# Attention groups loaded two ahead, weight units stored in two phases, and another order of additions in a fused attention and two-layer kernel

### What is the reference?

```python
# per chunk c of 32 queries; 4 batches, 8 heads, 768 positions, 64 wide, 8 memory keys
k_full = concat([mem_k, k[l_start:r_end]])          # 16 to the left, 8 to the right
a = exp(scale * q_c @ k_full.T - max); a = a / (sum(a) + 1e-9)
out[c] = a @ v_full
x = out as (3072, 512)
h = x @ w_in;  g = max(h, 0) + alpha * min(h, 0);  x = g @ w_out         # 512 -> 2048 -> 512
h = x @ w_in2; g = h * sigmoid(1.702 * h);         out = g @ w_out2      # 512 -> 2048 -> 512
```

### What does the change do?

Three edits are made.

1. **Attention groups.** A second load buffer `qkv_other` (4608 bytes per partition) is added beside `qkv_raw`, and all groups use the two in turn, with a semaphore each. `load_group(g)` waits until group g-2 has been split; the places of the loads in SP's queue and the semaphore values they wait for stay the same, and each fetches one group later than before.
2. **Weight units.** `pair_split` holds 4 blocks (its memory pays for the second load buffer). ACT writes hi of blocks 0 to 2 at step 5 (was 6), DVE lo at step 6 (was 7), ACT stores them (768 KB) at step 7; ACT writes hi of blocks 3 to 6 at step 9 (was 8) into the same memory after the first store has ended, DVE lo at step 10 (was 9), ACT stores them (1024 KB) at step 11.
3. **Additions of a span's totals.** The order is (1 += 0), (2 += 0) | (3 += 2), (5 += 2), (6 += 3) after `up 1` | (5 += 4), (4 += 3) after `up 2`. `copy_down(m, j)` waits only for the additions that read or write total j. SP stores totals 1 | 6, 5, 4 instead of 1 | 6, 4, 5, and at the end 1, 5, 4, 6 instead of 1, 4, 5, 6. In the last period `difference12` and `difference21` come after `add_down(10, 3)` and `add_down(10, 4)`; in the last down products two additions follow `down 2`, and one each `down 3`, `down 4` and `down 5` (before: one, one, three and none).

SP also waits for `head_taken` of all groups before `load_x(0)`, not after it. The rest of the diff renames and passes the buffers.

```diff
-        pair_split = at("pair_split", place["w_raw"], [P, PRODUCTS, 2, 2 * P], F32R)
+        pair_split = at("pair_split", place["w_raw"], [P, 4, 2, 2 * P], F32R)
+        qkv_other = at("qkv_other", place["pair_split"], [P, QKV])
-            def load_group(g):
-                sp.wait_ge(kv_lo_done, g)
-                sp.wait_ge(q_lo_done, g)
-                sp.dma_start(qkv_raw[:, :], qkv[g]).then_inc(qkv_loaded, DMA)
+            def load_group(g, h):
+                if not (isinstance(g, int) and g < 2):
+                    sp.wait_ge(kv_lo_done, g - 1)
+                    sp.wait_ge(q_lo_done, g - 1)
+                sp.dma_start(raw_of[h % 2][:, :], qkv[g]).then_inc(qkv_loaded[h % 2], DMA)
...
-                        if more or h + 1 < HEADS:
-                            load_group(HEADS * t + HEADS + h + 1)
+                        if more or h + 2 < HEADS:
+                            load_group(HEADS * t + HEADS + h + 2, h + 2)
...
-                        store_quad(m // PARTS - 1, 1, 6, 4)
-                        store_quad(m // PARTS - 1, 3, 4, 6)
-                        store_quad(m // PARTS - 1, 2, 5, 7)
+                        store_quad(m // PARTS - 1, 1)
+                        store_quad(m // PARTS - 1, 2)
+                        store_quad(m // PARTS - 1, 3)
...
+            def split_unit(u, first, last):
+                if first == 0:
+                    act.wait_ge(unit_loaded, DMA * (u + 1))
+                    act.wait_ge(unit_stored, ONE_FREE + 2 * DMA * u)
+                else:
+                    act.wait_ge(unit_summed, 4 * u + 4)
+                    act.wait_ge(unit_stored, ONE_FREE + 2 * DMA * u + DMA)
+                act.activation(pair_split[:, 0:last - first, 0, :], blocks[:, first + 1:last + 1, :],
+                               ACT.Copy).then_inc(unit_hi_done, 1)
+
+            def store_unit(u, first, last):
+                act.wait_ge(unit_lo_done, ONE_FREE + 2 * u + (1 if first == 0 else 2))
+                act.dma_start(pairs[u, first:last].rearrange("j p h n -> p j h n"),
+                              pair_split[:, 0:last - first, :, :].bitcast(F32)).then_inc(unit_stored, DMA)
+
+            def unit(u, step):
                 if step == 1:
                     load_unit(u)
-                if step == 6:
-                    act.wait_ge(unit_loaded, DMA * (u + 1))
-                    act.wait_ge(unit_stored, ONE_FREE + DMA * u)
-                    act.activation(pair_split[:, 0:3, 0, :], blocks[:, 1:4, :], ACT.Copy).then_inc(unit_hi_done, 1)
-                if step == 8:
-                    act.wait_ge(unit_summed, 4 * u + 4)
-                    act.activation(pair_split[:, 3:7, 0, :], blocks[:, 4:8, :], ACT.Copy).then_inc(unit_hi_done, 1)
+                if step == 5:
+                    split_unit(u, 0, 3)
+                if step == 7:
+                    store_unit(u, 0, 3)
+                if step == 9:
+                    split_unit(u, 3, 7)
                 if step == UNIT_EVERY + 1:
-                    store_unit(u)
+                    store_unit(u, 3, 7)
...
-                    act.wait_ge(y_mixed, 7 * (m // PARTS) - (5 if j == 0 else 0))
+                    act.wait_ge(y_mixed, mixed_count(m // PARTS - 1, [(2, 0), (1, 0), (5, 2), (4, 3), (4, 3), (5, 4),
+                                                                      (6, 3)][j]))
...
                         if n == PERIODS - 1 and j == 6:
                             combine(n)
-                            difference12(n)
-                            difference21(n)
...
                         if n == PERIODS - 1 and j == 3:
+                            difference12(n)
                             split_gs(2, g_mix[:, :, :], n)
                         if n == PERIODS - 1 and j == 4:
+                            difference21(n)
                             split_gs(3, g_sum[:, :, :], n)
...
                     if mixing and kind == "up" and j == 1:
-                        mix_at(m // PARTS - 1, 2)
-                        mix_at(m // PARTS - 1, 3)
+                        mix(span, 3, 2)
+                        mix(span, 5, 2)
+                        mix(span, 6, 3)
                     if mixing and kind == "up" and j == 2:
-                        mix_at(m // PARTS - 1, 4)
+                        mix(span, 5, 4)
+                        mix(span, 4, 3)
```

More of the change, by code:

```diff
@@ L239, in gs_pool_count, with mixed_count @@
             return 5 * n + ([0, 1, 4, 5, 6] if n == PERIODS - 1 else [0, 1, 6, 4, 5]).index(j) + 1
+        def mixed_count(span, pair):
+            order = [(1, 0), (2, 0), (3, 2), (5, 2), (6, 3), (5, 4), (4, 3)]
+            return 7 * span + order.index(pair) + 1
         def total_count(m, j, i):
@@ L299, in load_down, with store_quad @@
                 load_pair(down_ring, DOWN_RING, down_loaded, down_done, m, 1, j)
-            def store_quad(span, q, j, mixed):
+            def store_quad(span, q):
+                j, pair = [(1, (1, 0)), (6, (6, 3)), (5, (5, 4)), (4, (4, 3))][q]
                 rows, half = 2 * (q // 2), 2 * span + q % 2
@@ L304, in store_quad @@
                     if span < SPANS - 1 or q == 3:
-                        sp.wait_ge(y_mixed, 7 * span + mixed)
+                        sp.wait_ge(y_mixed, mixed_count(span, pair))
                     else:
@@ L337, in _ @@
             load_weights(EARLY)
-            load_group(HEADS)
+            load_group(HEADS, 0)
+            load_group(HEADS + 1, 1)
             tile(0, weights=True)
@@ L342, in _ @@
             tile(TILES - 2, more=False)
-            sp.wait_ge(unit_stored, ONE_FREE + DMA * UNITS)
+            sp.wait_ge(unit_stored, ONE_FREE + 2 * DMA * UNITS)
+            sp.wait_ge(head_taken, HEADS * TILES)
             load_x(0)
-            sp.wait_ge(head_taken, HEADS * TILES)
             for j in range(UP_RING):
@@ L559, in split_group_of_tile0 @@
             def split_group_of_tile0(h):
-                act.wait_ge(qkv_loaded_tile0[h % 2], DMA * (h // 2 + 1))
-                split_group(h, h, raw_of_tile0[h % 2])
+                act.wait_ge(qkv_loaded[h % 2], DMA * (h // 2 + 1))
+                split_group(h, h, raw_of[h % 2])
             split_group_of_tile0(0)
@@ L616, in tile @@
                 if attention:
-                    act.wait_ge(qkv_loaded, DMA * (HEADS * t + 1))
-                    split_group(g0, 0, qkv_raw)
+                    act.wait_ge(qkv_loaded[0], DMA * (HEADS // 2 * (t + 1) + 1))
+                    split_group(g0, 0, raw_of[0])
                 if last:
@@ L635, in tile @@
                         for h in splits(k):
-                            act.wait_ge(qkv_loaded, DMA * (HEADS * t + h + 1))
-                            split_group(g0 + h, h, qkv_raw)
+                            act.wait_ge(qkv_loaded[h % 2], DMA * (HEADS // 2 * (t + 1) + h // 2 + 1))
+                            split_group(g0 + h, h, raw_of[h % 2])
                     if first and kind == "up" and f + EARLY < FB:
@@ L644, in tile @@
                     for i, u in enumerate(units):
-                        split_unit(u, k - UNIT_EVERY * i)
+                        unit(u, k - UNIT_EVERY * i)
                 take_y(t)
@@ L823, in _ @@
             split_v_of_tile0(0)
[L824 removed]
+            split_q(0, 0, raw_of[0])
             dve.wait_ge(mask_ready, 2)
@@ L842, in split_xs, with split_unit, unit @@
                 dve.tensor_tensor(xs_lo[:, j], x_source(j), xs_hi[:, j], ALU.subtract).then_inc(xs_lo_done, 1)
-            def split_unit(u, step):
-                if step == 7:
-                    dve.wait_ge(unit_hi_done, 2 * u + 1)
-                    dve.tensor_tensor(pair_split[:, 0:3, 1, :], blocks[:, 1:4, :], pair_split[:, 0:3, 0, :],
-                                      ALU.subtract)
-                if step == 9:
-                    dve.wait_ge(unit_hi_done, 2 * u + 2)
-                    dve.tensor_tensor(pair_split[:, 3:7, 1, :], blocks[:, 4:8, :], pair_split[:, 3:7, 0, :],
-                                      ALU.subtract).then_inc(unit_lo_done, 1)
+            def split_unit(u, first, last):
+                dve.wait_ge(unit_hi_done, 2 * u + (1 if first == 0 else 2))
+                dve.tensor_tensor(pair_split[:, 0:last - first, 1, :], blocks[:, first + 1:last + 1, :],
+                                  pair_split[:, 0:last - first, 0, :], ALU.subtract).then_inc(unit_lo_done, 1)
+            def unit(u, step):
+                if step == 6:
+                    split_unit(u, 0, 3)
+                if step == UNIT_EVERY:
+                    split_unit(u, 3, 7)
             def tile(t, attention, first=False, units=()):
@@ L991, in _ @@
                 mixing = m > 0 and m % PARTS == 0
+                span = m // PARTS - 1
                 if 0 <= m < PERIODS - 1:
@@ L1009, in _ @@
                                 dve.wait_ge(y_added, total_count(m - 1, 6, 1))
-                                mix_at(m // PARTS - 1, 0)
```

(2 more changed lines are left out.)

97 lines of the change are left out of this document (43 added, 54 removed).

### Where does the old version spend its time?

How to read it: one execution, slowest core, us unless ns; L and a number is a source line. 1 busy time by engine, 2 the same in 40 slices (tenths; PEclk the granted TensorE clock), 3 DMA queues, 4 the chain that set the end, 5 groups by cost and what they waited for, 6 DMA issues and landing times. The chain is left out here.

```text
span 1231.5 us, 19185 instructions
## 1 busy us (share of the span) xinstructions
PE 1143.3 (93%) x6624; PEld 1041.4 (85%) x6624; DVE 886.2 (72%) x1233; ACT 566.1 (46%) x1230; POOL 609.6 (50%) x462
## 2 busy tenths in 40 slices
PE   5799999999899989999999999999997999979988
PEld 4789999999899889889999997887786877768866
DVE  7777577567577577575774627679986889887787
ACT  7565555455455455454554324533433344334330
POOL 6287355545454444552652515547534465544351
PEclk9799999999999999999999999999998999989998
DMA  5244143444443443443343216655576555547535
GB/s 186 100 154 160 66 154 136 142 135 135 142 152 118 153 143 116 162 149 111 116 169 139 80 45 239 204 190 179 181 264 203 183 203 171 180 148 253 190 118 171
DMA packets 83987, 192.02 MB, mean 156 GB/s; under 512 B 5568, under 2 KB 9664, under 8 KB 83904
## 3 DMA queue, kind: packets, MB, share of 16 engines
q1 hardware_dynamic: 67008, 153.12, 36.8%
q10 hardware_dynamic: 16896, 37.75, 9.1%
HBM read 148.91 MB, written 41.94 MB: 155 GB/s over the span
## 5 line engine op out<-in xcount | busy, mean ns | idle before, releaser
L470 POOL TENSOR_TENSOR gs_lo<-hidden,gs_hi 128x1024 fp32r<-128x1024 f32 x60 | 154.0, 2569 | 177.9 <-ACT gs_hi L670 177.9
L396 POOL TENSOR_TENSOR g_lo<-g_raw,g_hi 128x384 fp32r<-128x384 f32 x112 | 115.4, 1031 | 180.6 <-ACT g_hi L551 179.5
L1081 PE MATMUL p_h<-x_hi,w_hi 128*128 128x384 f32 x512 | 179.0, 350 | 5.4 <-DVE g_raw L802 4.2
L1097 PE MATMUL p_y<-g_hi,w_hi 128*128 128x384 f32 x512 | 176.6, 345 | 0.0
L1083 PE MATMUL p_h<-x_hi,w_lo 128*128 128x384 f32 x512 | 173.8, 339 | 0.0
L1082 PE MATMUL p_h<-x_lo,w_hi 128*128 128x384 f32 x512 | 173.6, 339 | 0.0
L1099 PE MATMUL p_y<-g_hi,w_lo 128*128 128x384 f32 x512 | 172.0, 336 | 0.0
L1098 PE MATMUL p_y<-g_lo,w_hi 128*128 128x384 f32 x512 | 171.8, 336 | 0.0
L551 ACT ACTIVATE g_hi<-g_raw 128x384 fp32r<-128x384 f32 x128 | 67.1, 524 | 219.4 <-DVE g_raw L802 219.2
L1107 PE MATMUL p_y<-gs_hi,down_ring 128*128 128x512 f32 x336 | 134.2, 399 | 22.0 <-ACT top L681 16.4
L1108 PE MATMUL p_y<-gs_lo,down_ring 128*128 128x512 f32 x336 | 133.1, 396 | 0.0
(11 more groups left out here) (140 smaller groups left out, 2896.4 us busy)
## 6 DMA issues: line engine op xcount, KB each, us to landing
up_ring<-pairs SPq DMA_DIRECT2D x84, 512.0 KB, 4.8
down_ring<-pairs SPq DMA_DIRECT2D x84, 512.0 KB, 3.9
qkv_raw<-qkv SPq DMA_DIRECT2D x60, 576.0 KB, 3.8
pairs<-pair_split ACTq DMA_DIRECT2D x16, 1792.0 KB, 7.8
w_raw<-weights SPq DMA_DIRECT2D x16, 512.0 KB, 4.5
w_raw<-halves ACTq DMA_DIRECT2D x16, 512.0 KB, 8.2
x<-y_out SPq DMA_DIRECT2D x32, 192.0 KB, 4.1
x_all<-x SPq DMA_DIRECT2D x3, 2048.0 KB, 8.4
```

Of the source, the lines that this page charges most:

```text
L396: pool.tensor_tensor(g_lo[:, f % GRING, :], g_raw[:, f % 2, :], g_hi[:, f % GRING, :], ALU.subtract).then_inc(g_lo_done, 1)
L470: pool.tensor_tensor(gs_lo[:, j], source, gs_hi[:, j], ALU.subtract).then_inc(gs_lo_pool, 1)
L1081: pe.matmul(o, w_hi[:, f, cols], x_hi[:, c, :], start=(c == 0), stop=False)
L1097: pe.matmul(o, w_hi[:, f, cols], g_hi[:, s, :], start=(f == 0), stop=False)
```

### How fast was the old version?

| | us |
|---|---|
| median of 3 runs (1232.71 to 1235.53) | 1233.11 |
| the profiled execution | 1233.27 |
| its span, first to last instruction | 1231.5 |
| PE busy in the span | 1143.3 (93%) |
| DVE, ACT, POOL busy | 886.2, 566.1, 609.6 |
| mean granted clock of PE | 0.982 of full |

### What did the forecast say?

PE was taken to lose time waiting: 28.4 us in tiles 1 to 6, 33.1 in the second stage. Tiles 1 to 6 -21, tile 0 -2 and the additions -16 make -39: 1233.3 to 1194.3 us, range 1186 to 1211.

### What happened to the run time?

New time over old: 0.9634, so faster.

Median of 4 runs: **1188.49 us** (1187.86 to 1191.13), against 1234.12 us (1232.71 to 1235.53, 4 runs) for the kernel before beside it. The ratio is 0.9634 [0.9614, 0.9654]: 45.6 us faster, where 39 were forecast. The profiled execution took 1188.75 us, with a span of 1187.1. PE is busy 1132.6 us of it (95%).

A forecast was written before the change was run, and what follows sets the result against it.

The forecast's parts named there:

- Part 3, -16: Second stage: reordered additions save 13.4 us at two span starts, 2.4 and 0.9 in the last period, less 0.7.
- The new stop at the span starts: PE's 7.80 us stop at each span start becomes one of 2.84 us at `up 4`, for DVE's `add_up`.
- a new stop as long as the one after which the clock stayed: Span starts: after the shorter stop PE's clock stays full, so the slow products' 1.5 and 2.0 us are saved too.
- two smaller ones: Last period: sign that the 4.9 us stop would become one near 2.5 us, or two smaller stops.
- The third addition's end: Span start: DVE's third addition, held behind a POOL instruction, ends at 932.3 us, exactly where it ended before.
- Tiles 1 to 6, -21: Tiles with weight units: score waits -9.6, `turn` waits -14.0, store wait +3.0, together -20.6, said as -21 us.
- Behind them go the score waits: Tiles 1 to 6: loads two ahead end ACT's load waits and with them PE's score waits, 9.6 us.
- The store wait, +3.0: Tiles 1 to 6: the second hi copy waits for the first store, charged 0.5 us in each of 6 tiles.
- Parts 1 and 2 each alone nearly free the `turn` waits: Tiles 1 to 6: loads two ahead or two-phase units each nearly end PE's x_raw waits; together all 14.0 us.
- Tile 0, -2: Tile without weight units: earlier loads save 2 us of PE's waits, bounds 0 and 3.9.
- The slower rival: Weight units: ACT's wait for the first store delays x_raw 16 times beyond 7.8 us; at 11 us, 1245; chance 0.03.
- the rival of the loads held up by other transfers: Group loads are issued earlier but held up by the transfers around them: 1216 us, chance 0.03.

The follow-up runs named there:

- e14: The changed kernel with the first store of each unit issued twice, the second hi copy waiting for both: 1191.29 us.
- e1: The kernel before with only the orders of the additions, of the stores of the totals and of the last period's differences changed: 1220.9 us.
- e3: The changed kernel with the edit of the additions undone, second load buffer and two-phase weight units kept: 1202.25 us.
- e2: The kernel before with only the weight units in two phases (moved copies and cut store), still one load buffer: 1204.39 us.
- e10: The kernel before with only the unit's store cut in two (blocks 0 to 2, then 3 to 6), copies at their old steps: 1212.57 us.
- e13: The kernel before with a unit's load issued ahead of the previous unit's store where both fall into one step: 1233.79 us.
- e12: The kernel before with group loads two ahead, second buffer in the memory of y_out, each tile's group 1 still one ahead: 1226.07 us.
- e11: The kernel before with only the units' hi and lo copies moved to other steps, one 1792 KB store as before: 1227.07 us.
- e5: The changed kernel with the first store of each unit issued four times, the second hi copy waiting for all: 1268.02 us.

### Why was the prediction right, and where not?

**The total**: 1188.5 against 1194.3, inside the forecast's own range. The two places were the right ones, and no rival took over. That it came within 6 us is in part luck: tiles 1 to 6 won 10 us more than forecast, and tile 0 took 5.6 us of that back in the profiled execution.

**Part 3, -16: right, with luck in the clock.** The rest of the span fell by 16.6 us. DVE's first instruction of `combine` in the last period divides it: it began at 1190.40 us before and 1149.12 after, so from the marker of tile 6 to it 526.4 us became 512.9, **-13.5** (the span starts and their later steps, forecast -12.7), and from it to the end 41.1 became 38.0, **-3.1** (forecast -3.3). The new stop at the span starts is 2.70 us (2.84 forecast) at the instruction named, and the clock stayed at full level here. That step of the working, a new stop as long as the one after which the clock stayed, is not safe: in e14 the clock fell after the same stops, and the rest of the span was 3.1 us longer. In the last period the sum is right by another way than told. The stops fell only from 4.9 to 4.5 us, since the steps to which the differences were moved stop PE 0.50 and 1.65 us; the working priced one shorter stop and named two smaller ones only as a sign to look for. From `combine` on, PE ran the same 123 matmuls, before and then after (PE's columns, then clock, DMA share, GB/s):

```profile
1190.40:1231.50 41.10, 30.94 (x123) 0.88 0.47 154
```

```profile
1149.12:1187.10 37.98, 28.59 (x123) 1.00 0.52 166
```

Of the 3.1 us, 2.35 are busy time of the same matmuls, mostly the clock, and 0.8 is waiting. In front of the old tiles (e1) and undone from the change (e3) the rest of the span measures part 3 at 16.3 and 16.0 us; the totals, 10 to 11 and 13.8, are blurred by tile 0.

The third addition's end was worked out from the ends of POOL's instructions, and it came there. (POOL's next end lies 2.2 us behind DVE's in those rows, 927.91 - 925.66 and 931.20 - 929.00, not 2.4 as the working says; the ends that it used are right.) The Trainium skill, "SBUF — State Buffer", section "SBUF: two separate sides", has the port pair shared by DVE and GpSimd as an exclusive lock held for a whole instruction; the traces after agree: three additions took 2.24 us and 6.74 us for two beside POOL's, and 1.21 us where POOL was idle.

**Tiles 1 to 6, -21: the sum was right in direction and 10 us short; three steps of it failed.**

1. *"Behind them go the score waits"*, credited to part 1 alone. Part 2 alone frees them too (e2), by the cut of the store (e10), which the prediction booked only as a cost, with 16 issues and 16 waits. I had read how long a 1792 KB store takes, but never what runs beside it. That 10 of the 16 loads for which ACT waits land beside such a store, and carry 29.2 of the 41.4 us, was there to be seen.
2. *The store wait, +3.0*: 0 in the change. ACT shows no wait for a 768 KB store that lands in 3.6 us, below the lower bound of 4.1 that I took from a transfer a quarter of its size. That bound was no bound: the 4.1 is the median of 192 KB stores of two kinds, 1.9 us at the end of tile 0, where no unit is stored, and 4.4 to 5.9 at the ends of tiles 1 to 4, beside the long store. In e2 ACT does wait for the first store (3.1 us, 4 times), and PE's stops do not show it; twice that store costs nothing in the tiles either (e14).
3. *Each stop was priced at its idle time, which is not the whole of it.* The prediction counted only the earlier trace rows. Idle time fell by 28.4 - 3.0 = 25.4 us, the stretch by 31.3. The rest is busy time of the same matmuls at the same full clock, from marker to marker, before and then after:

```profile
141.63:663.97 522.34, 493.95 (x3458) 1.00 0.40 135
```

```profile
145.19:636.19 491.00, 488.02 (x3458) 1.00 0.42 143
```

PE stops 31 times in the first and 4 times in the second, so the 5.9 us are 0.22 for each stop less. The other traces agree: 0.23 in e13 (30 stops), 0.25 in e10 (12). The PE rows above show where it goes: without a stop one matmul starts 0.23 us after the other; over the stop it is 905.27 - 902.18 = 3.09 us, of which 2.70 count as idle, and the next comes after 0.31. That is (3.09 - 0.23) + (0.31 - 0.23) = 2.94 lost for 2.70 shown.

A smaller slip: the 504 us of the earlier trace rows are not six whole tiles; from marker to marker they take 522.3, so a step is 2.7 us, not 2.6. No term hangs on the difference.

*"Parts 1 and 2 each alone nearly free the `turn` waits"* was right: 0.7 us left in e12, 1.0 in e2, of 14.0. It means that the parts overlap: e10, e11 and e12 alone give 22.5, 10.4 and 10.9 us in the tiles, 43.8 together, where 31.3 are to be had. On top of the units' two phases the second buffer adds 2.1 us (e2 against e3).

**Tile 0, -2: not seen.** It ended between 141.6 and 147.2 us in the profiles: 141.6 in the kernel before and 145.2 after, but 146.6, 145.7, 147.2 and 144.6 in e1, e10, e11 and e13, whose tile 0 has the code of before. The single profile of the kernel before is the earliest of all. A difference of 2 us can't be read there.

**The slower rival**: its mechanism is real (e5), and its threshold lies between 6.2 us (e14) and 10.7 us (e5) from the issue to the last landing, which takes in the 7.8 of the prediction. Its price is above the one worked out. At the actual size it plays no part.

**Why a group load lands later beside the long store.** The DMA share of the whole stage is 0.41, but in the 10.7 us that hold the store, the unit load and the group load it is 0.79, and 0.89 while the store is under way (441.19 to 449.07 us, 300 GB/s). The mean hid it, and it is from the mean that the prediction gave the rival of the loads held up by other transfers its 0.03. The Trainium skill, "DMA: Bandwidth & Descriptors", section "Queues, rings and completion order", has each DMA engine take packets from the queues in turn; by that a load should get its share beside a store of any length. The rows show a longer delay beside the longer store: ACT gets its load 10.7 us after the issue of a 1792 KB store (451.93 - 441.19 and 453.26 - 442.56) and 9.5 us after that of a 1024 KB one (438.85 - 429.40). That fits a load that shares nearly full engines with the store for as long as the store lasts, and it fits e13, where turning two of the three transfers round left the third as late. Open is how the engines divide their time: no run changed the sizes one by one.

### What carries over to other kernels?

For each load that an engine waits for, read from issue to landing and look at what else is under way, and at the DMA share of that stretch, not of the stage. Here a long store beside such loads was worth cutting in two although nobody waited for the store. Before two edits are summed, ask whether they remove the same wait: here three single edits gave 43.8 us apart and 31.3 together. When additions are moved on an engine that shares time with another, work out their ends from the other's instructions; the stop that is left was told to 0.14 us here. A part that is blurred in the total can be read in its own stretch, as part 3 was behind the marker of tile 6.

### What did the runs show of the hardware?

- Cutting one 1792 KB store into 768 and 1024 KB took the 512 KB unit loads from 8.2 to 5.8 us to landing and the 192 KB stores from 4.1 to 2.6 (medians, e10), and 23.3 us off the kernel.
- In the kernel before, a 192 KB store landed in 1.9 us at the end of tile 0 and in up to 5.9 us beside the 1792 KB one. 768 KB took 3.6 us, 1024 KB 5.0 (in the change).
- With the unit load issued ahead (e13), the store takes the delay instead: 9.7 us, and the load 4.9 (before 7.8 and 8.2).
- A stage with a mean DMA share of 0.41 held a stretch of 7.9 us at 0.89, with three transfers under way.
- A stop of PE costs 0.22 to 0.25 us more than its idle time where the clock stays full.
- Stops of 7.8 and 4.9 us came with a lower granted clock in every trace that has them. After stops of 2.7 us it stayed full twice in the change and twice in e1, fell twice in e14 and once of two times in e5; in e12 it fell after four stops of 1.9 to 3.1 us.
